# One store on another queue, and the order of small steps in the first two routing rounds of a fused attention and expert kernel

**Trace summary.** One profiled execution on the slowest core, in us unless ns is written; L12 is line 12 of the kernel. 1 busy time (PEld: TensorE's weight loads), 2 busy tenths in 40 slices (PEclk: granted clock), 3 DMA queues, 4 the chain that ended last, 5 costly groups with the idle time before them and its releaser, 6 DMA issues.

```text
span 796.7 us, 15969 instructions
## 1 busy us (share of the span) xinstructions
PE 771.1 (97%) x6317; PEld 649.0 (81%) x6317; DVE 501.5 (63%) x1047; ACT 220.1 (28%) x453; POOL 473.1 (59%) x469
## 2 busy tenths in 40 slices
PE   6899999999999999999999999998999999999996
PEld 4578888888888888888888788765987989989996
DVE  8887766555656666666654334477887878876221
ACT  1333322111211111112111211203244354353451
POOL 6899985555555555554654322406666775775971
PEclk8999999999999999999999999999999999999998
DMA  8875522212122222222103000015523605417501
GB/s 212 227 205 155 152 77 71 64 60 68 55 66 70 71 64 70 65 64 69 31 11 150 30 31 1 0 40 189 190 80 140 211 13 216 162 57 264 173 15 46
DMA packets 47081, 78.32 MB, mean 98 GB/s; under 512 B 6304, under 2 KB 32032, under 8 KB 46624
## 3 DMA queue, kind: packets, MB, share of 16 engines
q1 hardware_dynamic: 38352, 59.42, 23.2%
q10 hardware_dynamic: 5584, 8.46, 3.8%
q0 software_dynamic: 3072, 9.44, 3.4%
HBM read 67.85 MB, written 9.44 MB: 97 GB/s over the span
## 4 chain that ended last, share of the span: by engine, by line
PE 84%; DVE 10%; issue 2%; DMA 1%; POOL 1%; ACT 1%; POOLq 0%; SPq 0%; DVEq 0%; ACTq 0%
PE bank L1410 24%; PE bank L1412 22%; PE bank L1411 22%; PE bank L1427 3%; PE bank L1461 3%; PE bank L1444 2%; PE bank L1520 2%; PE bank L1677 2%; PE bank L1575 2%; DVE grid L1296 1%; PE bank L1736 1%; DVE both L929 1%; PE bank L1480 1%; POOL gl L539 1%; DMA xg<-x2rows,idx 1%
## 5 line engine op out<-in xcount | busy, mean ns | idle before, releaser
L539 POOL TENSOR_TENSOR gl<-g,gh 128x512 fp32r<-128x512 f32 x80 | 107.5, 1344 | 158.5 <-ACT gh L717 158.5
L1072 DVE TENSOR_SCALAR q<-bank,alpha_sb 128x512 f32<-128x512 f32 x96 | 71.9, 749 | 141.6 <-PE bank L1412 141.4
L717 ACT CAST gh<-g 128x512 fp32r<-128x512 f32 x80 | 49.7, 621 | 284.8 <-PE bank L1412 251.1
L1410 PE MATMUL bank<-xTh,win_h 128*128 128x512 f32 x288 | 113.4, 394 | 0.3 <-DVE xTl L965 0.3
L1412 PE MATMUL bank<-xTh,win_l 128*128 128x512 f32 x288 | 112.3, 390 | 0.0
L1411 PE MATMUL bank<-xTl,win_h 128*128 128x512 f32 x288 | 112.2, 390 | 0.0
L1410 PE MATMUL bank<-gh,wout_h 128*128 128x512 f32 x240 | 99.6, 415 | 1.1 <-DVE vs L956 0.5
L1412 PE MATMUL bank<-gh,wout_l 128*128 128x512 f32 x240 | 94.1, 392 | 0.0
L1411 PE MATMUL bank<-gl,wout_h 128*128 128x512 f32 x240 | 93.8, 391 | 0.0
L641 POOL TENSOR_TENSOR w1l<-raw,w1h 128x384 fp32r<-128x384 f32 x64 | 64.6, 1010 | 35.2 <-ACT w2h L798 35.1
L1410 PE MATMUL bank<-xeh,w1h 128*128 128x384 f32 x192 | 69.7, 363 | 0.0
(11 more groups left out here) (239 smaller groups left out, 1584.8 us busy)
## 6 DMA issues: line engine op xcount, KB each, us to landing
raw<-w SPq DMA_DIRECT2D x32, 768.0 KB, 8.4
rt<-rT SPq DMA_DIRECT2D x48, 96.0 KB, 2.8
vs<-v SPq DMA_DIRECT2D x48, 96.0 KB, 2.9
vn<-v SPq DMA_DIRECT2D x24, 192.0 KB, 2.9
x2rows<-x2n SPq DMA_DIRECT2D x24, 192.0 KB, 1.9
kt<-kT SPq DMA_DIRECT2D x44, 96.0 KB, 2.4
kn<-kN SPq DMA_DIRECT2D x20, 192.0 KB, 2.4
rn<-rN SPq DMA_DIRECT2D x20, 192.0 KB, 2.7
```

The costliest lines, as they stand in the source:

```text
L539: nc.gpsimd.tensor_tensor(gl[:, f % 2], g[:, f % 2], gh[:, f % 2].bitcast(F32), ALU.subtract).then_inc(gl_ready, 1)
L717: nc.scalar.copy(gh[:, f % 2], g[:, f % 2]).then_inc(gh_ready, 1)
L1072: nc.vector.tensor_scalar(q[:, f % 2], h, 0.0, alpha_sb[:, f:f + 1], ALU.min, ALU.mult).then_inc(q_ready, 1)
L1410: nc.tensor.matmul(o, a_h, b_h, start=first, stop=False)
```

**Old kernel.**

| what | value |
|---|---|
| median of the launches | 797.39 us |
| span of the profiled execution | 796.7 us |
| PE busy | 771.1 us (97%) |
| DVE busy | 501.5 us (63%) |
| chain that ended last | PE 84%, DVE 10%, issue 2%, DMA 1% |
| PE busy in 560 to 580, 580 to 600, 600 to 620, 640 to 660 us | 19.15, 19.56, 18.87, 19.80 us of 20 |
| last store to x2rows issued (SyncE's queue, L393) | 535.32 us |
| first expert's first weight loads issued (SyncE's queue, L455, L457) | 536.91, 537.42 us |
| ScalarE's first copy of those weights, after the load | 545.31 us |
| transposes of the first expert's three tiles (PE L1736) | 545.84 us, 546.47 us (two) |
| `digit` 2 of the second round (PE L1712) | 549.76 us |
| one product of the stream (three matmuls, on the chain) | 0.53 us |

**Computes.**

```python
x = attention(r, k, v, w, u)                       # 3072 x 384, fp32
h = x @ w_in
x = (np.maximum(h, 0) + alpha * np.minimum(h, 0)) @ w_out
logits = x @ w_gate                                # 3072 x 8
for idx in np.argsort(-logits.flatten()):          # greedy, cap = 384 rows each
    tok, e = idx // E, idx % E
    if assigned[tok] >= 0 or counts[e] >= cap:
        continue
    assigned[tok] = e
    counts[e] += 1
for e in range(E):
    mask = assigned == e
    out[mask] = np.maximum(x[mask] @ w1[e], 0) @ w2[e]
```

**Patch.** The last store of `x2rows` (tile 23) is issued on ScalarE's queue, right behind the copy that fills it, and no longer on SyncE's. In round 0 VectorE reads the inversion (`indices`) before it starts the next keys (`front_best`). In round 1 `rows_lo(0, 2)` stands before the second count's result, beside the other two, and no longer behind the `hits`. On TensorE, `body(0)` has `digit` 1 at position 2 (was 4), ahead of the first row transposes, and `digit` 2 at position 16 (was 6), behind the start of the stream; the later counts, digits, offsets and inverse of `body(0)` and all of `body(1)` stand two positions later, the transposes of `body(1)` one later; and two filling matmuls of `body(0)` are gone. `body(2)` and those behind it keep their positions.

```diff
--- before.py
+++ after.py
@@ -435,7 +435,7 @@
                 if b == 0:
                     load_next_heads(NCH - 1, 1)
             for c in range(NCH - 2, NCH):
-                for b in range(B):
+                for b in range(B if c < LAST else B - 1):
                     store(c, b)
 
             def load_expert(p):
@@ -741,6 +741,8 @@
                     nc.scalar.copy(lgT[:, cols], banks[5][:, cols]).then_inc(lgT_ready, 1)
                 for b in range(B):
                     out_rows(LAST, b)
+                act.wait_ge(x2n_ready, NT + OUT_PRE)
+                act.dma_start(x2rows[bass.ds((NT - 1) * P, P)], x2n[:, (B - 1) % 2]).then_inc(x2_stored[(B - 1) % 2], 16)
 
             act.sem_inc(x2n_ready, OUT_PRE)
             def first_keys(b):
@@ -1251,6 +1253,7 @@
                 if p == 1 and m == 2:
                     rows_lo(0, 0)
                     rows_lo(0, 1)
+                    rows_lo(0, 2)
                 if p == 1 and m == 4:
                     relu_lo(0, 0)
                 if p == 2 and m == 2:
@@ -1275,8 +1278,6 @@
 
             def while_placing(p, m):
 
-                if p == 1 and m == 2:
-                    rows_lo(0, 2)
                 if p == 2 and m == 4:
                     relu_lo(1, 0)
                 if p >= 2 and m == 2:
@@ -1357,11 +1358,8 @@
                 if p == 1:
                     relu_lo(0, 4)
                 dve.wait_ge(inverse_ready, 3 * p + 2)
-                if p == 0:
-                    front_best(slice(0, NT))
                 indices(p)
-                if p >= 1:
-                    front_best(slice(0, NT))
+                front_best(slice(0, NT))
                 front_rank(slice(0, NT))
                 if p >= 2:
                     relu_lo(p - 1, 4)
@@ -1778,12 +1776,12 @@
             def body(new):
 
                 q = new + 1
-                counts_at = ((2, 5, 18, 23, 27, 31), (7, 11, 15, 19, 23, 27), (3, 7, 12, 17, 21, 25))[new] if new < 3 else (2, 7, 11, 16, 21, 25)
-                digits_at = ((4, 6, 19, 24, 28, 32), (9, 13, 16, 20, 24, 28), (5, 10, 14, 18, 22, 26))[new] if new < 3 else (4, 9, 13, 17, 22, 26)
-                offsets_at = (36, 32)[new] if new < 2 else 30
-                inverse_at = (45, 41)[new] if new < 2 else 39 if new < E - 2 else 26
-                turns_at = ((2, 4, 4), (9, 11, 13), (7, 9, 11))[new] if new < 3 else (5, 7, 10)
-                busy_at = {2: 1, 4: 3, 5: 1, 6: 1} if new == 0 else {}
+                counts_at = ((2, 5, 20, 25, 29, 33), (9, 13, 17, 21, 25, 29), (3, 7, 12, 17, 21, 25))[new] if new < 3 else (2, 7, 11, 16, 21, 25)
+                digits_at = ((2, 16, 21, 26, 30, 34), (11, 15, 18, 22, 26, 30), (5, 10, 14, 18, 22, 26))[new] if new < 3 else (4, 9, 13, 17, 22, 26)
+                offsets_at = (38, 34)[new] if new < 2 else 30
+                inverse_at = (47, 43)[new] if new < 2 else 39 if new < E - 2 else 26
+                turns_at = ((2, 4, 4), (10, 12, 14), (7, 9, 11))[new] if new < 3 else (5, 7, 10)
+                busy_at = {2: 1, 4: 1, 5: 1, 6: 1} if new == 0 else {}
                 for at in range(6 * NF2):
                     if q < E - 1:
                         for m in range(2 * V3):
```

**Outcome.** The kernel now needs 0.98% more time.

The changed kernel took 805.59 us (median of five runs, 803.64 to 806.31) beside 797.39 us (also five runs, 797.25 to 798.95) of the kernel before: a ratio of 1.0098, 95% interval 1.0085 to 1.0111. It is slower by about 8 us. The profiled executions have spans of 803.8 and 796.7 us.

What follows compares the result with a forecast made beforehand. TensorE (97% busy) was taken as the bound, except in the chain before the first expert. First product 1.0 us earlier, cap about 0.5, idle time 0.3 less: 0.3 to 1.2 gained, likeliest 0.7; forecast 796.7 us, range 795.4 to 798.2.

Steps and rivals of the forecast that it cites:

- Positions two later (2 x 0.53 us) leave VectorE's rounds where they are in time.: In the search rounds: moving positions two products later was claimed not to shift VectorE's rounds in time.
- The cap on the gain: At the second expert's transposes, moved one position only: gain limited to about 0.5 us if they still wait for low parts.
- the 0.3 us of idle time: TensorE's idle time of 2.4 us between 560 and 620 us was claimed to shrink by some 0.3 us.
- The slower case that I named: Third round's inverse two positions later, next body's first count unmoved: VectorE has 4.2 us, TensorE waits there and at transposes, 799.2 us.
- the indices: After the first inversion: read before the two key steps, they and the gather start about 0.4 us earlier.
- the first weight load: With the last store moved, weight loads go about 1.4 us earlier, freeing ScalarE for the first transposed tile.
- the store was no limit: The last store, issued at 535.32 us, long before the gather, was claimed not to limit it.
- The stream's start: The first expert's first product was expected 1.0 us earlier, at 549.2 us where the stream began at 550.22.
- One reading behind this forecast: Before the stream: the third low part (549.63 to 550.17 us) was said to wait behind hits and the second digit's step.

**Why the prediction was wrong.**

The prediction was 796.7 us, a gain of 0.7; the kernel took 805.59 us, slower by 0.98%. In what follows, a body is the stretch of TensorE's list with 48 products (0.53 us each) in which the next expert's rows are searched for: each small `count` and `digit` there needs a result of VectorE and is needed by VectorE's next one. The first, second and third body are `body(0)`, `body(1)` and `body(2)` of the code.

**The main cause** is that the positions of the counts and digits in the second body were moved two products later, while what waits behind them moved by one (the row transposes) or not at all (the second expert's first product). With the new positions of the second body alone, put into the kernel before, it took 803.33 us beside 796.75 (+0.81%, interval 0.64 to 0.98). TensorE's list had two products between the first digit and the second row transpose, and two between the second digit and the second expert's first product. Now it has one and none. VectorE must turn each digit into a threshold (0.17 us), make the next grid (1.22 us) and only then the low part of the gathered tile (0.55 us), so TensorE waits 1.92 and 1.99 us where it waited 0.56 us and not at all. In the traces TensorE lost 7.5 us between the first expert's last hidden tile and the second expert's seventh (from 0.41 us ahead of the kernel before to 7.13 us behind): 3.4 us is what these two waits grew by, 0.8 us what a wait at the third body's first count grew by (0.97 us, was 0.21), and about 3.0 us the clock (below). The Trainium skill says on the page "TensorE: Matmul & The Clock Gate", section "Architectural detail: the array is 16× 32×32, not 1× 128×128", that VectorE's queue is strictly first in, first out. The trace agrees: the first tile's high part was ready at 577.24 us, yet its low part began at 579.13, behind a grid that had begun at 577.52.

**A second cause of the same kind** is the first body. With its third to sixth counts and digits, its offsets and its inverse two positions later, and nothing else changed in the kernel before, the kernel took 799.81 us beside 797.25 (+0.30%, interval 0.19 to 0.42). There the low parts of the hidden tiles stand behind the grids, and TensorE waits for them four times, 2.0 us in all. With these positions put back in both bodies, and the rest of the change kept (the first body's first two digits too), it took 797.14 us beside 797.25 (ratio 0.9996).

**The step that failed**: "Positions two later (2 x 0.53 us) leave VectorE's rounds where they are in time." I treated a position as slack for VectorE. But each later count or digit also holds VectorE. Its waits for TensorE between 550 and 576 us, in the kernel before (at a count, a digit and the inverse):

```profile
DVE rest L1303 <- PE bank L1677: 2.7, 4, 1.0
DVE bank L1307 <- PE bank L1712: 1.4, 3, 0.8
DVE odd_rows L1244 <- PE bank L1725: 0.4, 1, 0.4
```

and in the kernel after:

```profile
DVE rest L1304 <- PE bank L1675: 4.4, 5, 1.2
DVE odd_rows L1246 <- PE bank L1723: 1.2, 1, 1.2
DVE bank L1308 <- PE bank L1710: 0.6, 2, 0.3
```

The sum rose from 4.5 to 6.2 us, or to 7.3 us with the wait of 1.15 us at the third round's first digit, which was inside this stretch before (0.82 us) and ends behind it after. VectorE began the second round's second grid 1.7 us sooner (545.20, was 546.86), but the third round's first grid 0.5 us later (573.49, was 572.99). The lead was spent waiting for counts, and TensorE then waited for VectorE at four low parts of the hidden tiles (2.0 us): a lead of 2.39 us at the first product was 0.41 us at the first expert's last hidden tile.

**The cap on the gain had the wrong sign.** I said that the transposes, moved by one position only, would cap the gain near 0.5 us. That counts from the transpose to where it had been, and not from the digit before it to the transpose. The first distance says how early a consumer asks; the second says whether its producer can have run. And the prediction does not look at what stands at position 15, the second expert's first product, onto which digit 2 was moved. Its sum is loose too: the cap of 0.5 us and the 0.3 us of idle time make 0.8 us, and 1.0 and 0.3 us without the cap make 1.3 us, where it says 0.3 to 1.2.

**The clock was left out.** TensorE did almost nothing between 578 and 580 us (0.18 us busy of 2), worked again from 579.8 us, and the granted clock was at 0.50 (1.2 GHz) from 582 to 590 us; a matmul on the chain took 0.32 us there and 0.17 us at 1.00. The Trainium skill, on the same page under "Part 1: The HAM clock gate (the "warmup" mystery)", gives these as the two levels of the gate, 1.2 and 2.4 GHz; the trace agrees. With short matmuls in the two waits the clock stayed at 1.00 and the profiled execution was 3.0 us shorter; timed, 803.06 us (ratio 1.0082 beside 1.0098), a difference that the intervals do not establish.

**The slower case that I named did happen, but as a small part.** It was that the second body's later inverse, ahead of a first count of the third body that did not move, makes TensorE wait at this count: 799.2 us. TensorE does wait there, 0.97 us for the grid. With only the two early counts and digits and the transposes of the second body put back, this wait stayed and the kernel took 799.76 us beside 796.75; but with the whole second body put back, which takes this wait away, it still took 799.33 us. So most of that 799.76 is the first body's later positions, and the case's own share, 0.9 us in the trace, is not resolved in the timed runs.

**What was right.** Counted from the start of VectorE's last inversion step (`is_b`), the indices were begun 0.35 us sooner (2.48 us, was 2.83; forecast 0.4), the first weight load went 1.55 us sooner (forecast 1.4), and the store was no limit (issued at 534.57 us, the gather at 539.76). The stream's start was forecast 1.0 us earlier. From the same step to the first product it takes 11.23 us after, and 12.35 us in the kernel with the old beginning whose clock stayed at 1.00 (only its later positions differ): 1.12 us. In the profiled execution before it takes 12.89 us: its first row transpose began 0.24 us later (8.51 us after the same step, beside 8.27), and its clock was at 0.50 between 548 and 550 us. One reading behind this forecast was wrong: before the change the third low part (549.63 us) waited behind the hits only, and VectorE's step for the second digit (550.09 us) came after it. How much of the gain can be kept is open: the kernel that has it without the later positions took 797.14 us beside 797.25 (ratio 0.9996, interval 0.9987 to 1.0006), which shows no gain but does not exclude one of up to 1.0 us, and in its trace an estimated 0.6 us is left at the end.

**What to carry to other kernels.**

When small steps of a control loop are interleaved with bulk work on one in-order engine, a position is not slack but a distance between a producer and its consumer, through another engine's list. Before such steps are moved, write down for each one which item it releases on the other engine, what that engine does first, and how many products lie between it and the item that waits for the result: here 2.4 us of VectorE's work (577.32 to 579.68 us: 0.17, 1.22 and 0.55 us, and a further low part) needed more than one product of 0.53 us between. A gain at the start of a chain lasts only as far as the next hand-over keeps up: here 2.39 us of lead were 0.41 us one expert later, because the counts that hold VectorE stood two products later.

**What the runs showed that was not expected.**

Moving the second body's steps by two positions (2 x 0.53 us), without adding any work, cost 6.6 us (803.33 beside 796.75). The granted clock fell, at about 581.3 us, after a single stretch of 1.9 us without work (577.9 to 579.8 us) on a TensorE that is 96% busy over the span. With the old beginning it also fell, for some 3.5 us near 545 to 550 us, in two of three profiled executions (the kernel before, and the second body's positions alone), and not in the third (the first body's later positions alone); with the new beginning it stayed at 1.00 there in all five. From the inversion to the first product the two whose clock fell took 12.89 and 13.16 us, and the third 12.35. In the kernel before, 0.24 of the 0.54 us were there when the gathered rows came, at the first transpose (8.51 us beside 8.27), so the clock's part is an estimated 0.3 us; in the other one the transpose was not late (8.28), so it is some 0.8 us. One profiled execution thus carries a loss of 0.5 to 0.8 us that another does not, which is as large as the gain that was forecast.
